# Two tiles of the first expert computed from the rows of five of six chunks, in an attention, MLP and mixture-of-experts kernel

## The chip, the cores and the metric

The kernel runs as one program on one core of a Trainium2 chip. The metric is the device time of one execution in microseconds, shown as the median of three runs. Profiles come from one further execution, recorded by the hardware profiler; TensorE's granted clock in them is 1.00 at 2.4 GHz and 0.50 at 1.2 GHz.

## The reference

Windowed attention over 4 sequences of 576 tokens (8 heads of 64), an MLP, and a mixture of eight experts with one expert for each token:

```python
x = attention(q, k, v)                       # 2304 x 512
h = x @ w_in                                 # 512 -> 2048
x = (h * np.tanh(softplus(h))) @ w_out       # 2048 -> 512
logits = x @ w_gate                          # 8 experts
e_idx = np.argmax(logits, axis=1)
gate_w = softmax(logits)[np.arange(N), e_idx]
eom = 1.0 / (1.0 + np.exp(-(x @ w_output_gate)))
for e in range(E):
    mask = e_idx == e
    h = np.maximum(x[mask] @ w1[e], 0.0)     # 512 -> 1024
    ye = h @ w2[e]                           # 1024 -> 512
    out[mask] = gate_w[mask, None] * eom[mask, e, None] * ye
```

## The kernel before

**Precision.** Every large product is made of three: each operand is split into a rounded part and a rest (`_hi`, `_lo`, type float32r), and hi x hi, lo x hi and hi x lo are added up in PSUM. So weights and activations each need a rounding copy and a subtraction before TensorE can use them. ScalarE rounds weights (`w1_hi`, `w2_hi`, L623 to 635), POOL subtracts for w1 (`split_w1`, L1121), VectorE for w2 (`split_w2`, L993).

**First phase.** The 2304 tokens go through attention and MLP in six chunks of 384 tokens, one round of 16 steps for each (`round_` on every engine). In step st TensorE makes one slice of the first layer (`gemm1`, 12 matmuls, L397), and two steps later (`LAG`) the second layer's part of it (`gemm2`, 9 matmuls, L413). Between the two, VectorE clamps, ScalarE makes four activations (L669 to 678), VectorE multiplies and rounds (`make_g`, L818) and POOL subtracts (`subtract_g`, L1092). The attention of the next chunk and the routing of the chunk before stand in fixed steps of the same round, so the order on every engine is written out by hand. In the last round there is no attention left to do; the routing of the fifth chunk comes at steps 3 to 10 (`LAST_TURN_AT` and the following, L64): its rows are transposed, the logits made, the expert of each row found, its place in that expert's list worked out (`positions`, L885) and the rows scattered to DRAM by POOL's indirect DMA (`dispatch`, L1097). Places are counted in order of tokens, so after five chunks the list of each expert in DRAM is final as far as it goes. The first 128 places of every list are filled with empty rows at the start, whose id is out of bounds for the write of the output.

**Passage.** After the last round the sixth chunk goes through the same routing with nothing beside it: TensorE's part is L532 to 543, VectorE's L957 to 967 and, for the table of counts that steers all loops of the second phase, L969 to 990. The table holds for each expert its number of tiles, the number of tiles before it and where its last tile starts (count - 128, so that the last tile overlaps the one before).

**Second phase.** Each expert's list is worked off in tiles of 128 rows. SP loads a tile (`x_row`), TensorE transposes it (`transpose_x`, L545), VectorE splits it (`x_tile`, L1000: rounding copy, copy of gate and id, subtraction), TensorE multiplies it with w1 in two halves of 12 matmuls (`first_product`, L551), VectorE applies the maximum with 0 (`relu`, L1008), TensorE transposes the result (`transpose_hidden`, L564), VectorE splits it (`hidden_tile`, L1014), TensorE multiplies it with w2 (`second_product`, L570, 24 matmuls), VectorE scales it (`y_tile`, L1023) and POOL writes it out by an indirect DMA (`write_tile`, L1128). The order on TensorE is staggered (L583):

```python
def expert_round(t, e, own, nxt):
    first_product(t + 1, nxt)
    transpose_x(t + 2)
    second_product(t, e, own)
    transpose_hidden(t + 1)
```

**Weights and memory.** `w_hi` and `w_lo` hold 16 pieces: first the MLP's, later two experts' at a time (four pieces of w1, four of w2, by parity). `stage` takes w1 of the next expert, `stage_w2` its w2. Most of the second phase's buffers share memory with the first phase's (`phase1` and `phase2`), so the order in which they are listed says which of them can be written in the last round. Expert 0's w1 is loaded before the last round (L733) and rounded and split after it; its w2 is loaded by SP after the last first-layer product (L325 to 328).

Of the kernel before, what the change touches and what calls it, by code (L numbers as in the profile page):

```python
# [84 lines left out]
def build(nc, pack, masks, eye, tri, small, gates, sel, w_in, w_out, w1, w2, out):  # L85
# [5 lines left out]
    with ctx:  # L91
# [17 lines left out]
        table = sb("table", [1, 3 * NE], I32)  # L109
# [28 lines left out]
        cnt = sb("cnt", [1, 4, NE], F32, phase1)  # L138
# [7 lines left out]
        phase2 = ExitStack()  # L146
        stage_w2 = sb("stage_w2", [P, STAGES, PIECE], F32, phase2)
        x_row = sb("x_row", [P, ROW], F32, phase2)
        xe_hi = sb("xe_hi", [P, D], F32R, phase2)
        xe_lo = sb("xe_lo", [P, D], F32R, phase2)  # L150
        he = sb("he", [P, FE], F32, phase2)
        heT_hi = sb("heT_hi", [P, FE], F32R, phase2)
        heT_lo = sb("heT_lo", [P, FE], F32R, phase2)
        y_row = sb("y_row", [P, D], F32, phase2)
        meta = sb("meta", [P, 3, 2], F32, phase2)
        phase2.close()

# [87 lines left out]
        spare_banks = [misc, ps_s[:, 0, :], ps_s[:, 1, :]]  # L245

# [22 lines left out]
        def _(sp):  # L269
# [63 lines left out]
            sp.dma_start(x_row[:, :], xs[0:P, :]).then_inc(x_in, 16)  # L333

            def expert_rows(e):
# [3 lines left out]
                last_row = sp.value_load(table[0:1, bass.ds(e + 2 * NE, 1)], min_val=0, max_val=NE * CAP - P)  # L339
                with sp.If(tiles > 2):  # L340
                    with sp.Fori(1, tiles - 1) as j:
                        sp.wait_ge(xe_ready, base + j + 1)
                        sp.dma_start(x_row[:, :], xs[bass.ds(e * CAP + j * P, P), :]).then_inc(x_in, 16)
                with sp.If(tiles > 1):
                    sp.wait_ge(xe_ready, base + tiles)
                    sp.dma_start(x_row[:, :], xs[bass.ds(last_row, P), :]).then_inc(x_in, 16)
                return base + tiles
# [13 lines left out]
        def _(pe):  # L361
# [122 lines left out]
            def round_(c):  # L484
                turn_at, logits_at, join_at, ranks_at = steps_of(c)
                for st in range(NF):
# [12 lines left out]
                    if c > 0 and (st in turn_at or st in (logits_at, join_at, ranks_at)):  # L499
# [7 lines left out]
                        elif st == join_at:  # L507
                            join_parts(c - 1, misc)
                        else:
                            ranks(c - 1, misc)  # L510
                    if n >= LAG:
                        gemm2((n - LAG) // NF, (n - LAG) % NF)

# [18 lines left out]
            pe.wait_ge(ranks_read, last)  # L532
            spare = spare_banks
            turn_rows(last, 0, spare[0])
            turn_rows(last, 1, spare[1])
            pe.wait_ge(g_done, NCHUNK * NF)
            gate_logits(last, ps_h[0], [0])
            turn_rows(last, 2, spare[2])
            gate_logits(last, ps_h[0], [1, 2])
            ranks(last, ps_h[1])  # L540
            pe.wait_ge(rstep, R_SMALL * NCHUNK)
            pe.wait_ge(logits_read, NCHUNK)
            pe.matmul(ps_h[0][:, 0:NE], tri_sb[:, 1, :], before[:, 0, :], start=True, stop=True).then_inc(counts_full, 1)

            def transpose_x(t):  # L545
                pe.wait_ge(x_in, 16 * (t + 1))
                for k in range(KD):
                    mm = pe.transpose(misc[:, k * P:(k + 1) * P], x_row[:, k * P:(k + 1) * P], ident[:, :])  # L548
                mm.then_inc(tx_done, 1)

            def first_product(t, parity):  # L551
                pe.wait_ge(xe_hi_done, t + 1)
                for half in range(2):
                    for x, w in ((xe_hi, w_hi), (xe_hi, w_lo), (xe_lo, w_hi)):
                        if half == 0 and x is xe_lo:
                            pe.wait_ge(xe_ready, t + 2)
                        for k in range(KD):
                            o = parity * SET * PIECE + k * PIECE + half * 512
                            mm = pe.matmul(ps_h[half][:, :], x[:, k * P:(k + 1) * P], w[:, o:o + 512],  # L559
                                           start=(k == 0 and x is xe_hi and w is w_hi),  # L560
                                           stop=(k == KD - 1 and x is xe_lo))
                mm.then_inc(e1_done, 1)
# [25 lines left out]

            pe.wait_ge(counts_read, 1)
            transpose_x(0)  # L590
            pe.wait_ge(w1_lo, KD)
            first_product(0, 0)
            transpose_x(1)
            transpose_hidden(0)
            pe.wait_ge(table_ready, 1)
            def expert(e, own, last):
# [3 lines left out]
                with pe.If(tiles > 1):  # L600
                    with pe.Fori(1, tiles) as j:
                        expert_round(base + j - 1, e, own, own)
                if last:
                    second_product(base + tiles - 1, e, own)
                else:
                    pe.wait_ge(w1_lo, KD * e + 2 * KD)
                    expert_round(base + tiles - 1, e, own, 1 - own)
# [9 lines left out]
        def _(act):  # L617
# [19 lines left out]
            def fetch_w1(e, waits):  # L637
                for q in range(KD):
                    if waits:
                        act.wait_ge(w1_lo, KD * (e - 1) + q + 1)  # L640
                    act.dma_start(stage[:, q, :], w1[bass.ds(e * D + q * P, P), :]).then_inc(w1_staged[q], 16)

# [59 lines left out]
            def round_(c):  # L702
                for st in range(NF):
                    n = c * NF + st
                    G = NG * (c + 1) + st // 2
                    if c > 0 and st == LAG:
                        if c == 1:
                            act.wait_ge(padded, 16 * NE)
# [9 lines left out]
                    if c > 0 and st == steps_of(c)[2] + 1:  # L718
                        soft(c - 1)

# [12 lines left out]
            fetch_w1(0, False)  # L733
# [13 lines left out]
            fetch_w1(2, True)  # L747
            w2_hi(1)
            fetch_w2(2)
            act.wait_ge(table_ready, 1)  # L750

            def expert_weights(e, more):
                base = act.value_load(table[0:1, bass.ds(e + NE - 1, 1)], min_val=1, max_val=N // P + NE)
                act.wait_ge(e1_done, base)
                w1_hi(e)
                act.wait_ge(e2_done, base)
                w2_hi(e)
                if more:
                    fetch_w1(e + 1, True)
# [8 lines left out]
        def _(dve):  # L768
# [131 lines left out]

            def round_(c):
                for st in range(NF):
# [51 lines left out]
            dve.wait_ge(zeroed, 5)  # L954
            for c in range(NCHUNK):
# [7 lines left out]
            find_top(last, ps_h[0])  # L963
# [3 lines left out]
            positions(last, ps_h[1], CHOOSE + GATES)  # L967

            tc = 0  # L969

            def link(ins):
                nonlocal tc
                tc += 1
                ins.then_inc(table_step, 1)
                dve.wait_ge(table_step, tc)

# [257 lines left out]
```

## Time and profile before

| what | value |
|---|---|
| three runs | 826.74, 825.18, 827.73 us; median 826.74 |
| profiled execution | 827.01 us, its span 825.2 us, mean granted clock 0.983 |
| TensorE matmul busy | 784.5 us (95% of the span), 4432 instructions |
| VectorE, ScalarE, POOL busy | 515.8, 393.0, 254.5 us |
| DMA | 78.78 MB, mean 95 GB/s |
| chain that ended last | PE 92%, DVE 2%, ACT 2%, issue 1%, DMA 1%, POOL 1% |

PE is TensorE's matmul, PEld its load of weights, DVE is VectorE, ACT ScalarE, POOL GpSimd, SP SyncE. The span runs from the first to the last instruction; the time of the execution has some 2 us around it. Times inside the trace are microseconds from the span's start. An idle time stands with what ended it, read from semaphore events.

### The profile page before, as it was taken

How to read it: one execution, taken by the hardware profiler on the slowest of the kernel's cores; microseconds unless marked ns; L12 is line 12 of the kernel's file. 1: busy time of each engine (PE TensorE's matmuls, PEld its weight loads, DVE VectorE, ACT ScalarE, POOL GpSimd, SP SyncE). 2: the span in 40 equal slices, each digit the busy share in tenths (PEclk: the TensorE clock that was granted, in tenths of full speed). 3: DMA queues.
4: the chain of work that ended last, by engine and by line, in shares of the span. 5: the costliest groups of instructions: out<-in, count | busy, mean ns of one | idle time of the engine just before them, and what ended most of it. 6: DMA issues, size and time to landing. Idle time of an engine off the chain costs nothing.

```text
span 825.2 us, 13119 instructions
## 1 busy us (share of the span) xinstructions
PE 784.5 (95%) x4432; PEld 661.8 (80%) x4433; DVE 515.8 (63%) x1089; ACT 393.0 (48%) x946; POOL 254.5 (31%) x193
## 2 busy tenths in 40 slices
PE   5799999999999999999999999759999999999995
PEld 4688888888888888888888989537888888888883
DVE  5666665567556765675566343457676767767752
ACT  5588666666666666556655555612212113113000
POOL 5466421113211311131113213433505054154100
PEclk9999999999999999999999999869999999999998
DMA  9931111112111211121101201248273546644110
GB/s 333 357 100 36 36 37 36 36 35 75 37 36 36 75 36 36 36 75 36 36 1 56 86 1 40 102 155 306 94 237 98 195 140 191 203 140 140 52 38 25
DMA packets 33633, 78.78 MB, mean 95 GB/s; under 512 B 3920, under 2 KB 4720, under 8 KB 33584
## 3 DMA queue, kind: packets, MB, share of 16 engines
q1 hardware_dynamic: 18096, 36.06, 14.1%
q10 hardware_dynamic: 12368, 31.82, 11.5%
q0 software_dynamic: 3120, 10.26, 3.2%
q8 instruction: 29, 0.48, 0.2%
q14 instruction: 20, 0.16, 0.1%
HBM read 65.75 MB, written 12.37 MB: 95 GB/s over the span
## 4 chain that ended last, share of the span: by engine, by line
PE 92%; DVE 2%; ACT 2%; issue 1%; DMA 1%; POOL 1%; DVEq 0%; POOLq 0%
PE acc L423 24%; PE ps_h L408 24%; PE ps_h L559 15%; PE acc L578 14%; PE ps_s L373 4%; PE misc L392 2%; PE acc L567 2%; PE ps_s L385 2%; PE misc L548 1%; PE misc L434 1%; PE acc L392 1%; PE acc L385 1%; PE misc L450 0%; DMA stage<-in_pack 0%; ACT probsT L667 0%
## 5 line engine op out<-in xcount | busy, mean ns | idle before, releaser
L1094 POOL TENSOR_TENSOR g_lo<-u_sb,g_hi 128x384 fp32r<-128x384 f32 x96 | 96.8, 1009 | 338.5 <-DVE g_hi L826 338.3
L408 PE MATMUL ps_h<-xT_hi,w_hi 128*128 128x384 f32 x384 | 133.7, 348 | 1.2 <-DVE xT_lo L809 1.2
L408 PE MATMUL ps_h<-xT_hi,w_lo 128*128 128x384 f32 x384 | 129.8, 338 | 0.0
L408 PE MATMUL ps_h<-xT_lo,w_hi 128*128 128x384 f32 x384 | 129.7, 338 | 0.0
L672 ACT ACTIVATE u_sb<-u_sb 128x384 f32<-128x384 f32 x96 | 50.3, 524 | 165.6 <-DVE u_sb L815 165.6
L423 PE MATMUL acc<-w_hi,g_hi 128*128 128x512 f32 x288 | 120.0, 417 | 0.9 <-POOL g_lo L1094 0.9
L423 PE MATMUL acc<-w_hi,g_lo 128*128 128x512 f32 x288 | 113.2, 393 | 0.0
L423 PE MATMUL acc<-w_lo,g_hi 128*128 128x512 f32 x288 | 113.1, 393 | 0.0
L815 DVE TENSOR_SCALAR u_sb<-ps_h 128x384 f32<-128x384 f32 x96 | 53.5, 558 | 92.0 <-PE ps_h L408 92.0
L1126 POOL TENSOR_TENSOR w_lo<-stage,w_hi 128x1024 f32 (+1 forms) x32 | 75.7, 2396 | 35.9 <-ACT w_hi L627 26.3
L627 ACT ACTIVATE w_hi<-stage 128x1024 f32 (+1 forms) x32 | 31.6, 1048 | 112.4 <-issue 92.7
L821 DVE SCALAR_TENSOR_TENSOR u_sb<-u_sb,ps_h 128x384 f32<-128x384 f32 x96 | 53.0, 552 | 45.0 <-ACT u_sb L678 44.2
L408 PEld LDWEIGHTS ps_h<-xT_hi,w_hi 128*128 128x128 f32 x384 | 72.8, 190 | 3.9 <-issue 1.5
L408 PEld LDWEIGHTS ps_h<-xT_lo,w_hi 128*128 128x128 f32 x384 | 72.9, 190 | 2.3
L408 PEld LDWEIGHTS ps_h<-xT_hi,w_lo 128*128 128x128 f32 x384 | 72.6, 189 | 0.0
L578 PE MATMUL acc<-w_hi,heT_hi 128*128 128x512 f32 x168 | 68.1, 405 | 1.9 <-DVE heT_lo L1020 1.9
L423 PEld LDWEIGHTS acc<-w_hi,g_hi 128*128 128x128 f32 x288 | 54.1, 188 | 19.1 <-issue 3.1
L1132 POOL DMA_INDIRECT out<-y_row,id_out x21 | 20.8, 991 | 155.3 <-DVE y_row L1028 154.3
L578 PE MATMUL acc<-w_hi,heT_lo 128*128 128x512 f32 x168 | 66.3, 394 | 0.0
L578 PE MATMUL acc<-w_lo,heT_hi 128*128 128x512 f32 x168 | 66.2, 394 | 0.0
L423 PEld LDWEIGHTS acc<-w_hi,g_lo 128*128 128x128 f32 x288 | 54.1, 188 | 12.0
L423 PEld LDWEIGHTS acc<-w_lo,g_hi 128*128 128x128 f32 x288 | 54.2, 188 | 8.3
(149 smaller groups left out, 1452.9 us busy)
## 6 DMA issues: line engine op xcount, KB each, us to landing
stage<-in_w ACTq DMA_DIRECT2D x32, 512.0 KB, 6.0
stage<-in_pack SPq DMA_DIRECT2D x43, 352.0 KB, 3.0
stage_w<-in_w ACTq DMA_DIRECT2D x28, 512.0 KB, 4.3
x_row<-dispatched_x SPq DMA_DIRECT2D x22, 258.0 KB, 2.7
w_loaded<-in_w_in SPq DMA_DIRECT2D x8, 512.0 KB, 7.8
w_loaded<-in_w_out SPq DMA_DIRECT2D x8, 512.0 KB, 7.8
dispatched_x<-x2T SPq DMA_DIRECT2D x8, 258.0 KB, 5.8
stage_w<-in_w SPq DMA_DIRECT2D x4, 512.0 KB, 5.3
```

Of the source, the lines that this page charges most:

```text
L373: mm = pe.matmul(ps_s[0:QP, odd, pair * P:(pair + 1) * P], qk[d, pair * QP:(pair + 1) * QP], qk[d, K_OFF + pair * P:K_OFF + (pair + 1) * P ...
L385: mm = pe.transpose(to, probs_place(G)[:, h, :], ident[0:QP, 0:QP])
L408: mm = pe.matmul(ps_h[f % 2][:, 0:CHUNK], w[:, o:o + P], x[:, c % 2, k, :], start=(k == 0 and w is w_hi and x is xT_hi), stop=(k == KD - 1 ...
L423: mm = pe.matmul(acc[t][:, :], g[:, n % RING, t * P:(t + 1) * P], w[:, o:o + D], start=(f == 0 and g is g_hi and w is w_hi), stop=(f == NF ...
L559: mm = pe.matmul(ps_h[half][:, :], x[:, k * P:(k + 1) * P], w[:, o:o + 512], start=(k == 0 and x is xe_hi and w is w_hi), stop=(k == KD - ...
L578: mm = pe.matmul(acc[0][:, :], x[:, k * P:(k + 1) * P], w[:, o:o + 512], start=(k == 0 and x is heT_hi and w is w_hi), stop=(k == FE // P ...
L627: nc.scalar.activation(w_hi[:, bass.ds((e % 2) * SET * PIECE + q * PIECE, PIECE)], stage[:, q, :], ACT.Copy).then_inc(w_hi_done, 1)
L672: nc.scalar.activation(u, u, ACT.Exp).then_inc(u_ready, 1)
L815: nc.vector.tensor_scalar(u_sb[:, n % RING, :], ps_h[n % 2][:, 0:CHUNK], H_MAX, None, ALU.min).then_inc(h_clamped, 1)
L821: nc.vector.scalar_tensor_tensor(out=u, in0=u, scalar=1.0, in1=ps_h[n % 2][:, 0:CHUNK], op0=ALU.subtract, op1=ALU.mult, reverse0=True).the ...
L1094: nc.gpsimd.tensor_tensor(g_lo[:, n % RING, :], u_sb[:, n % RING, :], g_hi[:, n % RING, :].bitcast(F32), ALU.subtract).then_inc(g_lo_done, 1)
L1126: nc.gpsimd.tensor_tensor(w_lo[:, at], stage[:, q, :], w_hi[:, at].bitcast(F32), ALU.subtract).then_inc(w1_lo, 1)
```

## The change

Two tiles (`AHEAD_TILES`) of the first expert, places 0 to 255 of its list as filled by five chunks, are loaded, transposed and split in steps 13 and 15 of the last round (`X_AT`). The first expert's w1 is rounded and split in steps 6 to 12 and its w2 loaded through `stage` and half of it split in steps 9 to 15, each piece as soon as the MLP's weights in its place are used up. In the passage TensorE makes both first products between the routing steps of the sixth chunk (the second into the `ps_s` banks), then the first tile's second product. The expert resumes at the place where its list ended after five chunks (at most 256): the table gets a fourth row with that place, and its tile count is made for what is left. Loop indices of all tiles move by one, the empty rows cover places 128 to 255 of the first list too, and the second phase's buffers are laid out anew.

```diff
+AHEAD_TILES = 2
+W1_HI_AT = {6: 0, 7: 1, 9: 2, 10: 3}
+W1_LO_AT = {7: 0, 8: 1, 11: 2, 12: 3}
+W2_LOAD_AT = {9: 0, 10: 1, 13: 2, 14: 3}
+W2_HI_AT = {13: 0, 14: 1}
+W2_LO_AT = {14: 0, 15: 1}
+X_AT = {13: 0, 15: 1}
...
+            for t in range(1, AHEAD_TILES):
+                sp.dma_start(xs[t * P:(t + 1) * P, :], pad_rows).then_inc(padded, 16)
...
-            sp.wait_ge(h_ready, NCHUNK * NF)
-            for q in range(KD):
-                sp.dma_start(stage_w2[:, q, :].rearrange("p (k d) -> p k d", k=2),
-                             w2[q * 2 * P:(q + 1) * 2 * P, :].rearrange("(k p) d -> p k d", p=P)).then_inc(w2_staged[q], 16)
+            sp.wait_ge(dispatched, 16 * NT * last)
+            for t in range(AHEAD_TILES):
+                if t > 0:
+                    sp.wait_ge(xe_ready, t + 1)
+                sp.dma_start(x_row[:, :], xs[t * P:(t + 1) * P, :]).then_inc(x_in, 16)
             sp.wait_ge(dispatched, 16 * NT * NCHUNK)
-            sp.dma_start(x_row[:, :], xs[0:P, :]).then_inc(x_in, 16)
...
+                second = sp.value_load(table[0:1, bass.ds(e + 3 * NE, 1)], min_val=0, max_val=AHEAD_TILES * P)
...
+                    if c == last and st in X_AT:
+                        pe.wait_ge(ranks_read, last)
+                        transpose_x(X_AT[st])
                     if n >= LAG:
                         gemm2((n - LAG) // NF, (n - LAG) % NF)
...
+            pe.wait_ge(xe_ready, AHEAD_TILES + 1)
+            turn_rows(last, 0, spare_banks[0])
+            turn_rows(last, 1, spare_banks[1])
+            gate_logits(last, acc[0], [0])
+            turn_rows(last, 2, spare_banks[2])
+            gate_logits(last, acc[0], [1, 2])
+            pe.wait_ge(g_done, NCHUNK * NF)
+            pe.wait_ge(w1_lo, KD)
+            pe.wait_ge(xe_hi_done, 1)
+            first_half(0, 0, 0, h_banks, *xe[0])
+            ranks(last, acc[2])
+            first_half(0, 0, 1, h_banks, *xe[0]).then_inc(e1_done, 1)
+            pe.wait_ge(rstep, R_SMALL * NCHUNK)
+            pe.matmul(acc[1][:, 0:NE], tri_sb[:, 1, :], before[:, 0, :], start=True, stop=True).then_inc(counts_full, 1)
+            pe.wait_ge(xe_hi_done, 2)
+            first_half(1, 0, 0, s_banks, *xe[1])
+            pe.wait_ge(ranks_read, NCHUNK)
+            pe.wait_ge(counts_read, 1)
+            transpose_hidden(0)
+            first_half(1, 0, 1, s_banks, *xe[1]).then_inc(e1_done, 1)
+            pe.wait_ge(logits_read, NCHUNK)
+            second_product(0, 0, 0)
+            transpose_x(2)
+            transpose_hidden(1)
             pe.wait_ge(table_ready, 1)
...
+            def first_w2_load(q):
+                act.wait_ge(w1_lo, q + 1)
+                act.dma_start(stage[:, q, :].rearrange("p (k d) -> p k d", k=2),
...
+                    if c == last:
+                        if st in W1_HI_AT:
+                            q = W1_HI_AT[st]
+                            act.wait_ge(h_ready, last * NF + (q // 2 + 1) * QUARTER)
+                            w1_hi(0, [q])
+                        if st in W2_LOAD_AT:
+                            first_w2_load(W2_LOAD_AT[st])
+                        if st in W2_HI_AT:
+                            act.wait_ge(h_ready, last * NF + 3 * QUARTER)
+                            first_w2_hi(W2_HI_AT[st])
...
             act.wait_ge(h_ready, NCHUNK * NF)
-            w1_hi(0, range(KD - 1))
+            first_w2_hi(2)
+            first_w2_hi(3)
             for t in range(NT):
                 copy_rows(last, t)
-            w1_hi(0, [KD - 1])
             soft(last)
-            w2_hi(0)
-            act.wait_ge(x_in, 16 * 2)
-            fetch_w1(1, True)
+            fetch_w1(1, w2_lo)
             w1_hi(1)
+            act.wait_ge(table_ready, 1)
             fetch_w2(1)
...
+                    if c == last and st in X_AT:
+                        x_tile(X_AT[st], X_AT[st], *xe[X_AT[st]])
...
+            known = rt[0:1, 5, 0, 0:1]
+            nc.vector.tensor_scalar(cnt[:, 4, 0:1], known, float(AHEAD_TILES * P), None, ALU.min)
+            nc.vector.tensor_scalar(cnt[:, 5, 0:1], known, float(AHEAD_TILES * P), float(-P), ALU.min, ALU.add).then_inc(zeroed, 1)
...
-            split_w2(0, range(KD))
-            x_tile(0, 0)
             relu(0)
-            x_tile(1, 1)
...
+            link(nc.vector.tensor_tensor(cnt[:, 6, :], cnt[:, 0, :], cnt[:, 5, :], ALU.subtract))
...
             hidden_tile(0)
+            relu(1, s_banks)
+            x_tile(2, 2, *xe[0])
+            y_tile(0)
+            hidden_tile(1)
...
+                    if c == last and st in W1_LO_AT:
+                        split_w1(0, [W1_LO_AT[st]])
+                    if c == last and st in W2_LO_AT:
+                        first_w2_lo(W2_LO_AT[st])
...
-            split_w1(0, range(KD - 1))
+            first_w2_lo(2)
+            first_w2_lo(3)
+            pool.wait_ge(x_in, 16 * AHEAD_TILES)
             dispatch(last)
-            split_w1(0, [KD - 1])
             split_w1(1)
+            write_tile(0)
```

`first_w2_hi` and `first_w2_lo` are the rounding copy (ScalarE) and the subtraction (POOL) of one piece of w2 from `stage`; `first_half` is one half of `first_product` with its operands and bank as arguments.

## Rows read from the trace of the kernel before

**Rows 1.** Windows: stretch; length, busy PE, PEld, DVE, ACT, POOL; clock, DMA share, GB/s.

```profile
440.00:520.00 80.00, 80.00 (x427) 71.73 (x426) 34.89 (x102) 43.55 (x90) 24.04 (x24) 1.00 0.14 51
...
530.00:540.00 10.00, 1.68 (x7) 1.43 (x6) 8.26 (x35) 4.21 (x6) 4.21 (x4) 0.51 0.18 69
...
600.00:700.00 100.00, 100.00 (x482) 81.75 (x481) 71.05 (x115) 23.43 (x24) 33.04 (x19) 1.00 0.52 167
```

**Rows 2.** Chain of waits, last round to third tile: start us, us, what.

```profile
492.66 0.22 PE misc L464 x2
...
525.22 0.45 PE misc L434 x4
...
530.07 0.22 DVE logits L849
...
537.74 3.20 DMA dispatched_x<-rows,pos_i
...
540.96 2.62 DMA x_row<-dispatched_x
...
545.67 8.13 PE ps_h L559 x24
...
556.27 1.19 issue
557.45 7.40 PE ps_h L559 x24
...
571.76 5.61 PE ps_h L559 x24
577.37 0.44 PE misc L548 x4
577.80 5.58 PE acc L578 x24
583.39 0.87 PE acc L567 x8
```

**Rows 3.** Timeline, end of the last round: start, us, engine, line, operation [idle before <-releaser].

```profile
518.49 0.53 ACT L672 ACTIVATE u_sb<-u_sb 128x384 f32<-128x384 f32 x1 [1.86 <-DVE u_sb L815]
...
520.81 0.55 DVE L821 SCALAR_TENSOR_TENSOR u_sb<-u_sb,ps_h 128x384 f32<-128x384 f32 x1 [2.35 <-ACT u_sb L678]
...
521.83 0.99 POOL L1094 TENSOR_TENSOR g_lo<-u_sb,g_hi 128x384 fp32r<-128x384 f32 x1 [3.13 <-DVE g_hi L826]
...
522.88 0.50 PE L423 MATMUL acc<-w_hi,g_hi 128*128 128x512 f32 x1 [0.90 <-POOL g_lo L1094]
```

**Rows 4.** Timeline of ScalarE: DMA issues and roundings of weights.

```profile
449.52 2.43 ACTq L641 DMA_DIRECT2D stage<-in_w  x4
...
520.68 2.94 ACT L627 ACTIVATE w_hi<-stage 128x1024 fp32r<-128x1024 f32 x3
```

**Rows 5.** Timelines of POOL and VectorE, 692 to 708 us.

```profile
692.79 9.49 POOL L1126 TENSOR_TENSOR w_lo<-stage,w_hi 128x1024 f32 x4 [6.69 <-ACT w_hi L627]
...
697.62 2.34 DVE L1034 COPY meta<-meta 128x2 f32<-128x2 f32 x1
```

**Rows 6.** Single lines: count, ns min/median/max, first and last start.

```profile
L1004 DVE COPY meta<-x_row x22: 157/160/1604, 545.4 to 804.2; 128x2 f32<-128x2 f32 x22
...
L997 DVE TENSOR_TENSOR w_lo<-stage_w,w_hi x32: 1210/1218/3362, 537.0 to 776.1; 128x1024 f32 x28, 128x1024 fp32r<-128x1024 f32 x4
```

**Rows 7.** Windows of one microsecond, columns as in rows 1.

```profile
530.00:531.00 1.00, 0.03 (x1) 0.00 (x0) 0.79 (x5) 0.00 (x0) 0.00 (x0) 0.62 0.00 0
...
550.00:551.00 1.00, 1.00 (x4) 0.79 (x3) 0.00 (x0) 0.00 (x0) 0.00 (x0) 0.64 0.00 0
...
810.00:811.00 1.00, 0.00 (x0) 0.00 (x0) 0.97 (x2) 0.00 (x0) 0.88 (x1) 1.00 0.00 0
```

**Rows 8.** SP's branch behind its value loads; landing of the tile loads.

```profile
L340 SPq COMPARE_BRANCH  x8: 34/42/50, 543.7 to 757.4; - x8
...
DMA to landing us min/median/max: 2.5/2.7/5.9
```

More of the change, by code:

```diff
@@ L108, in build @@
         smalls = sb("smalls", [P, small.shape[1]])
-        table = sb("table", [1, 3 * NE], I32)
+        table = sb("table", [1, 4 * NE], I32)
         id_out = sb("id_out", [P, 1], I32)
@@ L510, in round_, with transpose_x @@
                             ranks(c - 1, misc)
+                    if c == last and st in X_AT:
+                        pe.wait_ge(ranks_read, last)
+                        transpose_x(X_AT[st])
                     if n >= LAG:
                         gemm2((n - LAG) // NF, (n - LAG) % NF)
+            def transpose_x(t):
+                pe.wait_ge(x_in, 16 * (t + 1))
+                for k in range(KD):
+                    mm = pe.transpose(misc[:, k * P:(k + 1) * P], x_row[:, k * P:(k + 1) * P], ident[:, :])
+                mm.then_inc(tx_done, 1)
             scores(0)
@@ L530, in _ @@
                 gemm2(last, f)
[L532 to L549, printed above, removed]
+            def first_half(t, parity, half, banks, hi, lo):
+                for x, w in ((hi, w_hi), (hi, w_lo), (lo, w_hi)):
+                    if half == 0 and x is lo:
+                        pe.wait_ge(xe_ready, t + 2)
+                    for k in range(KD):
+                        o = parity * SET * PIECE + k * PIECE + half * 512
+                        mm = pe.matmul(banks[half], x[:, k * P:(k + 1) * P], w[:, o:o + 512],
+                                       start=(k == 0 and x is hi and w is w_hi),
+                                       stop=(k == KD - 1 and x is lo))
+                return mm
@@ L551, in first_product @@
             def first_product(t, parity):
                 pe.wait_ge(xe_hi_done, t + 1)
[L553 to L561, printed above, removed]
@@ L601, in expert @@
                     with pe.Fori(1, tiles) as j:
-                        expert_round(base + j - 1, e, own, own)
+                        expert_round(base + j, e, own, own)
                 if last:
-                    second_product(base + tiles - 1, e, own)
+                    second_product(base + tiles, e, own)
                 else:
                     pe.wait_ge(w1_lo, KD * e + 2 * KD)
-                    expert_round(base + tiles - 1, e, own, 1 - own)
+                    expert_round(base + tiles, e, own, 1 - own)
             with pe.Fori(0, NE // 2 - 1) as pair:
@@ L962, in _ @@
                                       ).then_inc(x2T_ready, 1)
-            find_top(last, ps_h[0])
+            find_top(last, acc[0])
             for part in range(3):
@@ L1064, in _ @@
                     with dve.Fori(1, tiles) as j:
-                        beside(base + j)
+                        beside(base + j + 1)
             tiles = dve.value_load(table[0:1, NE - 1:NE], min_val=1, max_val=N // P)
@@ L1070, in _ @@
                 with dve.Fori(0, tiles - 1) as j:
-                    beside(base + j)
-            y_tile(base + tiles - 1, last=True)
+                    beside(base + j + 1)
+            y_tile(base + tiles, last=True)
         @block.gpsimd
@@ L1095, in subtract_g, with split_w1, first_w2_lo @@
                                         ALU.subtract).then_inc(g_lo_done, 1)
+            def split_w1(e, pieces=range(KD)):
+                for q in pieces:
+                    at = bass.ds((e % 2) * SET * PIECE + q * PIECE, PIECE)
+                    pool.wait_ge(w_hi_done, e * SET + q + 1)
+                    nc.gpsimd.sem_inc(turns, 1)
+                    nc.gpsimd.tensor_tensor(w_lo[:, at], stage[:, q, :], w_hi[:, at].bitcast(F32), ALU.subtract).then_inc(w1_lo, 1)
+            def first_w2_lo(q):
+                at = slice((KD + q) * PIECE, (KD + q + 1) * PIECE)
+                pool.wait_ge(w_hi_done, KD + q + 1)
+                nc.gpsimd.tensor_tensor(w_lo[:, at], stage[:, q, :], w_hi[:, at].bitcast(F32), ALU.subtract).then_inc(w2_lo, 1)
             def dispatch(c):
@@ L1119, in _ @@
             subtract_g(NCHUNK * NF - 1)
-            def split_w1(e, pieces=range(KD)):
-                for q in pieces:
-                    at = bass.ds((e % 2) * SET * PIECE + q * PIECE, PIECE)
-                    pool.wait_ge(w_hi_done, e * SET + q + 1)
-                    nc.gpsimd.sem_inc(turns, 1)
-                    nc.gpsimd.tensor_tensor(w_lo[:, at], stage[:, q, :], w_hi[:, at].bitcast(F32), ALU.subtract).then_inc(w1_lo, 1)
             def write_tile(t):
```

141 lines of the change are left out of this document (76 added, 65 removed).

## The prediction

> **What bounds the kernel now.** The stage windows come first: they show which engine has no room in which stretch [rows 1]. In the last round of the MLP (440 to 520 us) and in the expert stage (600 to 700 us) TensorE is busy for the whole stretch at full clock, while no other compute engine passes 72% and DMA moves 51 and 167 GB/s. Between them lies the passage: from 530 to 540 us TensorE works 1.7 of 10 us, at a granted clock of 0.51. Only there can time be had without less TensorE work.
>
> The chain of waits through the passage says why [rows 2]. TensorE turns the last chunk's rows (525.22), the logits are read at 530.07, a run of small VectorE steps picks the experts, POOL's indirect DMA dispatches the rows (last one 537.74, landed 540.94), they are read back as the first tile (2.62), and only then comes a product, at 545.67, in 8.13 us. The second tile's first product starts at 557.45 and takes 7.40, the third's at 571.76 takes 5.61. From there a tile is a closed round of TensorE work: 5.61 + 0.44 + 5.58 + 0.87 = 12.50 us.
>
> The input's first expert has 326 rows (counted from the reference on its inputs), 273 of them in the first five chunks: three tiles before; after the change two tiles ahead and one behind for the last 70 rows. All experts have 21 tiles either way. I therefore measure the change at one point, **the start of the first product of the third tile**; what follows it is the same work.
>
> **The change part by part.** *Removed:* the wait for the dispatch ahead of the first tile, and the rounds of tiles 0 and 1 behind it. *Last round, TensorE:* four added transposes, 0.44 us, in step 13 and in step 15. They wait for loads: the first tile's rows were dispatched in step 10, three steps of 4.14 before, against 3.20 for a dispatch and 2.62 for a read; the second is asked for a step and a half before step 15. No stall. Step 13 costs 0.44; step 15's transposes fall into the 0.90 us that TensorE waits for the last g_lo [rows 3].
>
> *Last round, ScalarE:* a step lasts 4.14 us (POOL's subtraction and the 3.13 of idle ahead of it), and the four activations take 2.3 (518.49 until VectorE's next step at 520.81) [rows 3]. A rounding of weights costs 0.98 (2.94 for three), a DMA issue 0.61 (2.43 for four) [rows 4]. The fullest steps (9, 10, 13, 14) come to 3.9 us, inside the step, and g_lo is ready 3.1 us before TensorE wants it: nothing. The waits put on this queue are for POOL work one or two steps older. *POOL* gets one split of 2.4 us in each of six steps beside its own 1.0: it fits. *SP* loses four weight loads and gets two tile loads and a pad; the pad and two memsets lie under the weight loads of the first 45 us: nothing, at most 0.3.
>
> *Where POOL and VectorE meet.* While POOL subtracts (four pieces of 2.37 from 692.79), a VectorE copy of two numbers takes 2.34 us and ends with a POOL piece [rows 5]; the copy of a row's gate and id takes up to 1.60 against a median of 0.16 [rows 6]. In step 15 that copy comes at about 519.6 (transposes to 518.6, clamp, cast 0.7) while POOL splits a piece of w2 from 519.1 to 521.5. The split of x then ends at 522.2, and make_g, due at 520.81 + 0.44, starts 0.95 late, the last second-layer product with it. So the turning of the rows starts at 525.22 + 0.44 + 0.95 = 526.6. Bounds: 525.7 without the hold, 529 if a whole further piece holds.
>
> *The passage.* From there to the end of the logits nothing is changed: 530.07 - 525.22 = 4.85, to 531.45. Now TensorE goes straight on: two first products in four halves 2 x 5.61 = 11.22, six small matmuls for ranks and counts 0.66 (two in 0.22 in the round, 492.66), the hidden transposes 2 x 0.87, the second product 5.58, the third tile's transposes 0.44: 19.64 at full clock. The small VectorE steps lie beside it: those for the positions under the second half, relu (1.30) under the third; the hidden split, 2.6 in all, has 2.8 under the fourth.
>
> One thing is late. The table of counts (some 2 us) runs behind relu, and POOL starts its next split 4.7 us after the positions: the table's last subtraction meets it. VectorE's subtraction of two SBUF tensors took up to 3.36 us against 1.22 [rows 6], so I let one step of the table wait 2 us, and the hidden split queued behind it comes 0.35 late for TensorE. The Trainium skill (GPSIMD Engine Reference, Key points) says that POOL shares its SBUF interfaces with VectorE, in contention with instructions in a two-port mode or with two SBUF inputs. Were copies alone held, the sum would be 0.35 lower; by that rule it is as taken.
>
> *The clock.* It is at half in the mean of 530 to 531, where TensorE had only small matmuls since 525, and rises at 550.6, inside the first product [rows 2, 7]. After the change the same logits, 16 columns wide, stand between the large matmuls, so I expect the fall as the first half starts. A first product begun at half clock took 7.40 and 8.13 against 5.61: 1.8 and 2.5 more. I take 2.1; bounds zero (no fall) and 2.5.
>
> *Value loads.* Before the second tile they stood open for 1.19 us (556.27) [rows 2], just behind a wait that had ended late. From 600 to 700 us several experts change and TensorE is busy 100.00 of 100 us [rows 1]: there the queue runs ahead of them. If the third tile is in, so it does here: zero, bound 1.19.
>
> *Added waits.* POOL's last dispatch now waits for both early tiles to be read; they are in before step 15 ends, some 17 us before the positions. ScalarE's loads for the second expert wait for the split of the first w2 (done by 529) and for the table (545); behind them stand only that expert's weights, which TensorE wants at 553.5 + 12.5 at the earliest. POOL splits them by some 552: nothing.
>
> *The third tile's load* waits for the dispatch and the table, then for four value loads on SP (three and a branch took from the issue at 540.96 to 543.7 [rows 2, 8], so some 3.2): table 545.0, issue 548.2. Landing takes 2.7 us (2.5 to 5.9) [rows 8]: 550.9, and TensorE wants it at 552.2. Hidden, with 1.3 us to spare.
>
> **Sum:** 531.45 + 19.64 + 0.35 + 2.1 = 553.5 against 571.76, a gain of 18.2. The profiled execution took 827.01 (span 825.2), 0.27 above the median of the runs; 827.01 - 18.2 = **808.8 us**.
>
> **Rivals.**
> *A: the clock never falls.* For it: TensorE idled through 810 to 811 us between large matmuls, at clock 1.00 [rows 7]. Against: the fall at 530. Gain 20.3: 806.7.
> *B: the third tile is late.* Two weight sets now load in the same stretch as the dispatch and the tile. With 5.9 us of landing it comes 1.9 late, 0.5 of the value loads stands open behind it, and the clock can fall a second time (7.40 - 5.61 = 1.8): up to 4.2, so 809 to 813.
> *C: the last round stalls.* POOL's six steps and ScalarE's four fullest overrun the step by some 0.5 each: up to 4 us, 810 to 813. Against: the 3.1 us in hand would have to go first.
> *D: one tile more.* With under 256 rows of the first expert in five chunks the change pays for a short tile, 12.5: 821. Against: 273.
> *E, slower: the clock stays low.* It stayed at half for 20 us, since TensorE's work was broken up [rows 1, 7]. If waits for relu, hidden split and tile break up the new passage too, every microsecond of its work costs another. It decides once more than 20.3 + 2.5 = 22.8 us of full-clock work runs at half clock, past the resumed tile's start; low through the first resumed round as well, it costs 19.6 + 12.5 on A's 806.7: 839. Against: the stretch holds large matmuls in a row, and one first product sufficed at 545.67.
>
> **Numbers.** Forecast 0.47, A 0.20, B 0.19, C 0.08, D 0.03, E 0.03. A change of 0.3%, 2.5 us, is about what a measurement can tell from none. All but E are faster, with 0.01 for mishaps that add up: 0.96, same 0.01, slower 0.03. The range runs from A without the hold in step 15 (805.7) to the upper ends of B and C (813): 805.5 to 813.5.
>
> **What would show it.** Right: the third tile's first product starts some 18 us earlier; four product halves stand between logits and second product, the first at half clock; the copy of gate and id in step 15 takes about 2 us; last round's steps last as before. Wrong: TensorE idle ahead of the third tile's transposes by over 1 us (B), idle before first-layer matmuls in the last round (C), 22 output writes (D), granted clock 0.5 beyond 540 us (E), or a new wait for weights at the second expert.

## The result, and the profile after

The changed kernel took **820.26 us** (median of five runs, 817.99 to 822.66) beside 827.3 us before: ratio 0.9913 with a 95% interval of 0.9893 to 0.9932. It is faster, as forecast, but by 7.0 us instead of 18.2. The profiled execution took 820.29 us (span 818.4).

The chain of waits of the changed kernel, from the last second-layer product to the resumed expert (start us, us, what), answers to [rows 2]:

```profile
526.41 2.36 PE acc L441 x9
533.53 2.90 PE ps_h L565 x12
536.78 2.90 PE ps_h L565 x12
541.94 9.61 DVE u_sb L1095
555.90 7.09 DMA x_row<-dispatched_x
565.30 5.84 PE ps_h L565 x24
571.59 5.48 PE acc L589 x24
```

The turning of the last rows starts where the first piece ends, at 528.77, and the third tile's first product at 565.30. That passage took 46.54 us before (525.22 to 571.76) and takes 36.53 now; the forecast was 26.9. Behind it the same work takes 253.1 us to the end of the span, 253.4 before. That the two agree is chance. The second products are some 0.11 us shorter (5.47 against 5.58), which brings the last of them 1.8 us forward; that last one, behind a wait of 1.89 us as before, took 7.34 us instead of 5.88, at a granted clock of 0.50 from 804.1 to 807.5. One line of the chain before, and one after:

```profile
811.15 5.88 PE acc L578 x24
```

```profile
802.90 7.34 PE acc L589 x24
```

In the middle of the first chain stand two pieces that nobody had put there: one small VectorE multiplication of 9.61 us, and a tile load of 7.09.

The windows (columns as in [rows 1]) show the rest of the kernel unharmed and the hole:

```profile
440.00:520.00 80.00, 80.00 (x426) 71.36 (x426) 40.27 (x108) 49.65 (x96) 34.84 (x28) 1.00 0.22 74
530.00:540.00 10.00, 9.89 (x60) 8.65 (x61) 5.29 (x30) 1.49 (x3) 2.12 (x3) 1.00 0.32 114
550.00:560.00 10.00, 6.17 (x18) 4.93 (x19) 6.00 (x11) 2.64 (x3) 1.46 (x1) 0.66 0.61 234
...
552.00:553.00 1.00, 0.00 (x0) 0.00 (x0) 0.92 (x4) 0.00 (x0) 0.00 (x0) 0.50 0.00 0
...
558.00:559.00 1.00, 1.00 (x6) 0.78 (x5) 0.00 (x0) 0.38 (x1) 0.00 (x0) 0.84 1.02 383
```

The old hole is filled: TensorE works 9.89 of the 10 us from 530 to 540 (1.68 before) at full clock. The new one lies around 550. The timelines of the engines (start, us, engine, line, operation, in brackets the idle time before and who ended it) show what happens there:

```profile
521.74 2.11 DVE L954 COPY meta<-x_row 128x2 f32<-128x2 f32 x1
...
541.62 0.29 DVE L1094 TENSOR_REDUCE cnt<-u_sb 1x8 f32<-1x144 f32 x1
541.94 9.60 DVE L1095 TENSOR_TENSOR u_sb<-cnt,smalls 1x64 f32<-1x64 f32 x1
551.58 0.21 DVE L1096 TENSOR_REDUCE cnt<-u_sb 1x8 f32<-1x64 f32 x1
...
552.29 0.67 DVE L1053 CAST heT_hi<-acc 128x512 fp32r<-128x512 f32 x1
...
542.14 9.32 POOL L1163 TENSOR_TENSOR w_lo<-stage,w_hi 128x1024 fp32r<-128x1024 f32 x4
...
552.40 1.95 ACTq L687 DMA_DIRECT2D stage_w<-in_w  x4
554.39 1.94 ACTq L672 DMA_DIRECT2D stage<-in_w  x4
...
553.84 0.76 PE L589 MATMUL acc<-w_hi,heT_hi 128*128 128x512 f32 x1 [7.48 <-DVE heT_lo L1055]
...
563.03 0.66 PE L538 MATMUL misc<-ident,x_row 128*128 128x128 f32 x4 [1.39 <-DMA x_row<-dispatched_x]
...
565.30 1.18 PE L565 MATMUL ps_h<-w_hi,xe_hi 128*128 128x512 f32 x4 [0.75 <-issue]
```

The table's multiplication of 64 numbers (L1095) starts 0.2 us before POOL begins its row of four remainder pieces, and ends 0.1 us after the row does. The hidden split stands behind the table on VectorE's queue, so TensorE sits idle for 7.48 us. In that idle time the granted clock falls to 0.5 (at 551.5) and stays there until 558.3, so the second product takes some 7.8 us instead of 5.58. The table also releases ScalarE's eight weight loads of 512 KB each (four of L687, and four of L672 behind them on the queue): they go out from 552.4, while SP needs until 555.90 for its value loads before it asks for the third tile, which therefore lands among them, in 7.09 us.

### The profile page after: what moved, and what is told of

Same layout as the page of the kernel before. It is cut to its first block, busy times and chain, and to the rows that moved or that the text cites. A ratio compares the mean times of both kernels' runs of the same rounds, so it can differ in the third digit from the quotient of the medians.

```text
span 818.4 us, 13142 instructions
## 1 busy us (share of the span) xinstructions
PE 783.1 (96%) x4432; PEld 661.0 (81%) x4433; DVE 523.2 (64%) x1090; ACT 393.7 (48%) x946; POOL 263.7 (32%) x197
## 4 chain that ended last, share of the span: by engine, by line
PE 92%; DVE 4%; ACT 1%; DMA 1%; issue 1%; SPq 0%; POOL 0%; DVEq 0%; POOLq 0%
PE acc L441 25%; PE ps_h L426 24%; PE ps_h L565 14%; PE acc L589 14%; PE ps_s L391 4%; PE misc L410 2%; PE acc L578 2%; PE ps_s L403 2%; DVE u_sb L1095 1%; PE misc L538 1%; DMA x_row<-dispatched_x 1%; PE misc L452 1%; PE acc L410 1%; PE acc L403 1%; PE misc L468 0%
```

## The experiments

**POOL's row behind the table.** One wait is added, so that the row and the table no longer meet:

```diff
             dispatch(last)
+            pool.wait_ge(table_ready, 1)
             split_w1(1)
```

> POOL waits for the table before it splits the second expert's w1. Measured from the turning of the last chunk's rows to the third tile's first product, the passage took 36.5 us in the changed kernel. Theory (POOL's four pieces in a row hold VectorE's multiplication of two SBUF tensors in the table, 9.6 us, and everything behind it): the multiplication takes 0.2 us, the table is ready 13.9 us after the turning instead of 23.6, the passage takes 24 to 27 us, the time is 808 to 811 us. Rival 1 (the 9.6 us belong to the instruction itself or to the dispatch beside it): it still takes about 9.6, passage 36 to 37, time 820. Rival 2 (the third tile's landing of 7.1 us among weight loads is what counts): the multiplication is short, but the passage stays above 32 us, time 816 or more.

Measured 814.28 us (813.36 to 814.98), ratio 0.9861 (0.9842 to 0.988): 11.4 us off the kernel before beside it, where the change alone took 7.0 off. The timeline, its fourth line from the chain:

```profile
543.39 0.22 DVE L1095 TENSOR_TENSOR u_sb<-cnt,smalls 1x64 f32<-1x64 f32 x1
...
544.64 9.47 POOL L1163 TENSOR_TENSOR w_lo<-stage,w_hi 128x1024 fp32r<-128x1024 f32 x4 [1.09 <-DVE table L1099]
...
545.78 0.69 DVE L1055 TENSOR_TENSOR heT_lo<-acc,heT_hi 128x512 fp32r<-128x512 f32 x1
...
549.65 6.34 DMA x_row<-dispatched_x
...
556.04 0.66 PE L538 MATMUL misc<-ident,x_row 128*128 128x128 f32 x4 [2.79 <-DMA x_row<-dispatched_x]
```

The multiplication takes 0.22 us and TensorE's wait for the hidden split is gone. The hidden split now runs beside POOL's row and takes its usual 0.69 us: its first operand is in PSUM. The hold is shown as the cause of the 7.48 us. The passage takes 29.7 us, not the 24 to 27 expected: the tile's load still falls among the weights (6.34), and in this profile the first product's first half ran in part at half clock, which cost some 1.5 us.

**Gaps between POOL's pieces.** POOL waits for its own piece before it begins the next:

```diff
-            split_w1(1)
+            for q in range(KD):
+                pool.wait_ge(w1_lo, KD + q)
+                split_w1(1, [q])
```

> POOL waits for the end of each piece of the second expert's w1 before it starts the next one, so the four pieces no longer stand in a row in its pipe. Theory (a row of pieces holds VectorE for all of the row): the multiplication in the table is let in after one piece, 2.0 to 2.6 us instead of 9.6, one more step of the table can wait for a second piece, the passage takes 27 to 30 us instead of 36.5. Rival (VectorE waits until POOL has no more work, gap or not): about 9.6 again, passage 36 to 38.

Measured 817.55 us (one run). Timeline:

```profile
543.55 2.68 DVE L1095 TENSOR_TENSOR u_sb<-cnt,smalls 1x64 f32<-1x64 f32 x1
...
546.51 2.23 DVE L1097 TENSOR_SCALAR cnt<-cnt 1x8 f32<-1x8 f32 x1
...
548.97 2.33 DVE L1099 CAST table<-cnt 1x32 int32<-1x32 f32 x1
...
546.35 2.37 POOL L1163 TENSOR_TENSOR w_lo<-stage,w_hi 128x1024 fp32r<-128x1024 f32 x1 [0.20 <-POOL w_lo L1163]
```

With 0.20 us between pieces, a held step gets in at the next gap. But three steps of the table were held by one piece each, where two at most were expected, and TensorE still waited 4.79 us; the passage took 35.3 us, not 27 to 30. Some 1.5 us of it are not the hold's: the first half ran in part at half clock here (4.44 us, 2.90 in the changed kernel).

**A longer row.** POOL makes the same four pieces once more ahead of the row, in a place of `w_lo` that the second expert's w2 overwrites later, so eight stand in a row:

```diff
+            for q in range(KD):
+                at = slice(SET * PIECE + q * PIECE, SET * PIECE + (q + 1) * PIECE)
+                pool.wait_ge(w_hi_done, SET + q + 1)
...
+                nc.gpsimd.tensor_tensor(w_lo[:, (SET + KD + q) * PIECE:(SET + KD + q + 1) * PIECE], stage[:, q, :], w_hi[:, at].bitcast(F32), ALU.subtract)
             split_w1(1)
```

> The changed kernel in which GpSimd writes the four remainder pieces of the second expert's first weights twice, eight pieces in a row without a gap instead of four (9.3 us more of it; the values stay). Theory (a step of VectorE's that reads SBUF is held until GpSimd's row ends, however long the row is): the table's multiplication takes 18.5 to 19.3 us (after: 9.60), TensorE waits 16 to 17.5 us for the hidden rows' split (after: 7.48), time 828 to 831 us. Rival (a held step is let in after a bounded time, near 9.6 us, and the row's length matters no further): the multiplication stays near 9.6 us, another step may be held by the rest, time 820 to 826 us.

Measured 828.31 us (one run), as the theory said, and above all nine runs of the kernel before beside it (824.57 to 827.39). Timeline:

```profile
541.83 18.79 DVE L1095 TENSOR_TENSOR u_sb<-cnt,smalls 1x64 f32<-1x64 f32 x1
...
542.03 9.32 POOL L1227 TENSOR_TENSOR w_lo<-stage,w_hi 128x1024 fp32r<-128x1024 f32 x4
551.31 9.22 POOL L1163 TENSOR_TENSOR w_lo<-stage,w_hi 128x1024 fp32r<-128x1024 f32 x4
...
562.91 0.77 PE L589 MATMUL acc<-w_hi,heT_hi 128*128 128x512 f32 x1 [16.66 <-DVE heT_lo L1055]
```

One piece holds for 2.2 to 2.7 us, four for 9.60, eight for 18.79: in the passage the hold lasts as long as the row, with no bound in this range.

**Which steps are held.** The constant factor is copied to PSUM first, so that the multiplication has one SBUF input:

```diff
-cnt[:, 1:2, :].to_broadcast([1, NE, NE]), pre, ALU.mult
+cnt[:, 1:2, :].to_broadcast([1, NE, NE]), misc[0:1, 0:NE * NE].rearrange("p (e k) -> p e k", e=NE), ALU.mult
```

> The constant factor of the table's multiplication is read from PSUM, so that this instruction has one SBUF input; POOL's four pieces stand in a row beside it as before. Theory (only instructions with two SBUF inputs wait for the whole row of POOL's pieces, copies and scalings with one SBUF input wait for one piece at most): the multiplication takes 0.2 to 0.4 us instead of 9.6; the scaling two lines on takes up to 2.4; the last addition, with two SBUF inputs, then waits for the rest of the row, and the table is ready within 1 us of when it was (some 23 us after the turning). Rival (what waits is any VectorE instruction that comes while POOL holds the row): the multiplication takes about 9 us again.

Measured 819.97 us (one run). Timeline:

```profile
543.42 0.21 DVE L1097 TENSOR_TENSOR u_sb<-cnt,misc 1x64 f32<-1x64 f32 x1
543.66 0.21 DVE L1098 TENSOR_REDUCE cnt<-u_sb 1x8 f32<-1x64 f32 x1
543.90 9.06 DVE L1099 TENSOR_SCALAR cnt<-cnt 1x8 f32<-1x8 f32 x1
...
543.62 9.31 POOL L1165 TENSOR_TENSOR w_lo<-stage,w_hi 128x1024 fp32r<-128x1024 f32 x4
```

The hold moved to the scaling of eight numbers two steps later, an instruction with one SBUF input. That two SBUF inputs are needed for a hold of the whole row is refuted. The multiplication itself ended as the row began (543.63 and 543.62), so this run does not show it inside the row; in the changed kernel it had started just as long, 0.20 us, before the row, and was held. The reduce between them ran inside POOL's row in 0.21 us. The Trainium skill (Advanced Engine Details and Errata, VectorE Performance Modes) says that GpSimd and VectorE instructions in a two-port mode block each other, and lists source and destination in SBUF among that mode's conditions: the held scaling here and the held cast of the run with gaps agree with it, and so does the hidden split, which reads PSUM and was not held. Here the block lasted 9.06 us. The held multiplication, with two SBUF inputs, is the other case of the rule that the prediction names.

**The tile's load ahead of the weights.** ScalarE waits for the third tile before its loads:

```diff
+            act.wait_ge(x_in, 16 * (AHEAD_TILES + 1))
             act.wait_ge(table_ready, 1)
             fetch_w2(1)
```

> ScalarE issues the second expert's w2 and the third expert's w1 only when the third tile is in. Theory (the 7.1 us of the tile's landing are eight weight loads of 512 KB in flight): landing 2.5 to 3.0 us, no wait of TensorE ahead of the third tile's transposes, passage 34 to 35 us instead of 36.5, since the hold of 9.6 us stays. Rival (the landing is long for another reason, such as rows just written): landing stays near 7, passage 36.5.

Measured 821.3 us (one run). TensorE no longer waits for the third tile; the weights then meet the fourth, as one line of the timeline shows:

```profile
573.14 0.66 PE L538 MATMUL misc<-ident,x_row 128*128 128x128 f32 x4 [2.06 <-DMA x_row<-dispatched_x]
```

Its time lies among those of the changed kernel (817.99 to 822.66). The passage took 36.3 us, but 1.55 of them are the first half, partly at half clock here (4.45 us against 2.90); without that it comes to some 34.8, as expected. What is gained there is lost to the next tile, which meets the weights instead.

**Both waits.**

> Both edits, POOL's wait for the table and the third tile ahead of the weights. Theory (two costs, hold and landing, the second partly behind the first): passage 24 to 25 us, 12 less than the changed kernel's 36.5, TensorE without a wait from the logits to the third tile, time 807 to 809 us. If only the hold counted: the same as with POOL's wait alone. If the landing did: most of the gain is seen with the tile first alone.

Measured 811.58 us (811.01 to 812.79), ratio 0.983 (0.981 to 0.985). Three rows of its chain:

```profile
540.57 5.54 DMA dispatched_x<-rows,pos_i
...
549.59 2.67 DMA x_row<-dispatched_x
554.62 6.89 DMA x_row<-dispatched_x
```

One row of its timeline:

```profile
552.31 0.66 PE L538 MATMUL misc<-ident,x_row 128*128 128x128 f32 x4 [1.08 <-DMA x_row<-dispatched_x]
```

The third tile lands in 2.67 us, as forecast for the change, and its first product starts at 554.61. The passage takes 26.5 us, above the 24 to 25 expected, and the time lies above the 807 to 809. That it meets the 26.9 of the prediction is luck. In this profile the clock stayed at 1.00 (the prediction has 2.1 us for a fall), while TensorE still waited 1.08 us for the third tile and 0.77 for the value loads (the prediction has zero for both): the last dispatch lands only at 546.11, and SP's value loads behind it take until 549.59. The fourth tile (6.89) still costs 1.10 us of waiting.

**Step 15 without POOL's piece.** `W2_LO_AT = {14: 0}`; the second piece is split behind the round.

> The split of the second piece of w2 moves from step 15 to the end of the last round; nothing else changes. Theory (that split holds the copy of gate and id in step 15, and with it the last second-layer product): the copy takes 0.16 us instead of 1.8 to 2.1, and the turning of the last rows starts 0.9 to 1.0 us earlier after the round's first product (75.7 to 75.9 us instead of 76.7). Rival (the last round is longer for another reason, such as ScalarE's or POOL's added work): the copy is short, but the round stays at 76.5 us or more.

Measured 819.31 us (one run): the copy took 0.16 us, and the last round 76.0 us instead of 76.73. The hold of the copy in step 15 is shown; it cost the round 0.73 us, a little under the 0.95 that the prediction took.

**Together.** Both waits, step 15, `fetch_w1(2)` behind `w2_hi(1)` and the fourth tile, and SP's value loads ahead of its wait for the dispatch:

> All edits together: POOL's split of the second expert's w1 waits for the table; the second expert's w2 waits for the third tile and the third expert's w1 for the fourth; the split in step 15 is moved; SP makes its value loads ahead of the wait for the dispatch. Theory (each of these waits was paid): from the turning to the third tile's first product 23 to 25 us instead of 36.5, no wait for the third or fourth tile above 0.3 us, the round 0.9 us shorter, time 806 to 809 us. Rival (the dispatch of the last chunk sets the third tile's time whatever stands behind it): the third tile still comes late by 1 us or more, time 810 to 812.

Measured 808.39 us (806.41 to 811.01), ratio 0.9771 (0.9748 to 0.9794): as much as was forecast for the change itself, by edits that the forecast did not have. The third tile is no longer waited for, the fourth still for 1.00 us. The profiled execution, the slowest of five, has a passage of 27.5 us, not the 23 to 25 expected: its first half ran at half clock (5.31 us).

**The place of the buffers.** The last round began at 449.87 us before and at 452.04 after. The changed table is 32 bytes longer, and all buffers of the first phase lie 32 bytes further. The kernel *before* with `table = sb("table", [1, 4 * NE], I32)` and nothing else:

> The kernel before with 32 bytes more in the table, unused, so that every buffer behind it in SBUF moves by 32 bytes as it does in the changed kernel. The changed kernel came to its last round 2.1 us later (452.0 against 449.9), in five profiles of five, though nothing of the change stands there. Theory (the place of the first phase's buffers sets it): the last round's first product starts at 451.5 to 452.2. Rival (the two memsets, the pad and the waits at the start cost it): 449.7 to 450.1. Second question: the second product of a tile took 5.58 us before and 5.47 in the changed kernel; if the same shift does that, it shows here too, and the time is the same as before within 1 us.

Measured 823.3 us (one run; before beside it 824.37 to 828.52): last round from 451.78, first product 5.45 to 5.47 instead of 5.61. So 1.9 of the 2.2 us come from the place, not from the added operations. The changed kernel with `spare = sb("spare", [P, 8])` in front of the first phase:

> The changed kernel with 32 unused bytes put in front of the first phase's buffers, so that every buffer behind them lies 32 bytes further. Theory (a matmul's stationary operand is read faster from a buffer at a multiple of 64 bytes than from one 32 bytes beside it): the buffers of the first phase and the tile's rows come to a multiple of 64 bytes, the hidden rows come off it. So the last round starts near 449.9 us as before the change (after: 452.0), the first product takes 5.45 to 5.5 us (after: 5.61) and the second 5.58 (after: 5.47); time 817 to 818.5 us. Rival (the 2.1 us come from the rows padded or the operations added in the rounds): the last round starts at 452, the products stay, time 820.

Measured 819.14 us (819.05 to 820.9), ratio 0.9926 (0.9912 to 0.9941), not told apart from the changed kernel by its time; but the last round starts at 450.35, the first product takes 5.50 and the second 5.59, so each moved in the direction expected. The best kernel with both shifts (`rest` 8 numbers longer as well) and with the second expert's w2 loaded in two steps:

> The best kernel so far (808.39 us) with three edits: all three groups of buffers at a multiple of 64 bytes, and the second product's weights of the second expert loaded in two steps, two pieces behind the third tile and two behind the fourth. Theory: last round from 449.4 us (808.39's: 451.43), about 20 rounds shorter by 0.14 us each, the fourth tile's wait of 1.00 us gone: 2.1 + 2.8 + 1.0 off, 802 to 804 us. Rival (the place of a buffer does not set a product's rate): 807 to 808.5 us.

Measured **805.72 us** (804.16 to 806.2), ratio 0.9756 (0.9742 to 0.9771): above the 802 to 804 expected. No tile is waited for any more, and the passage (chain) takes 24.3 us:

```profile
524.32 2.35 PE acc L442 x9
531.42 2.84 PE ps_h L566 x12
...
544.03 5.60 PE acc L590 x24
550.95 5.68 PE ps_h L566 x24
...
563.54 5.47 PE ps_h L566 x24
```

But its last round starts at 450.56, not 449.4, and the second product stays at 5.60 us. One more try put the hidden rows at a multiple of 128 bytes (`rest` another 16 numbers longer):

> The best kernel so far (805.72 us) with the hidden rows' buffers 64 bytes further, so that they come from 64 past a multiple of 128 bytes to a multiple of 128; nothing else is changed. Theory (in the expert stage a stationary operand is read at the full rate from a multiple of 128 bytes only: single products of 389 ns there, 394 at 64 past it, 396 at 32 and 96): the second product's matmuls take 389 ns instead of 394 and the second product 5.46 to 5.48 us instead of 5.60, about 20 of them in the expert stage, 2.4 us off: 802.5 to 804 us. Rival (the rate follows from something else than the place of these buffers): the second product stays at 5.60 us, 805.5 to 806 us.

Measured 806.02 us (805.86 to 807.62), second product 5.57 to 5.60: the theory of 128 bytes fell. Single matmuls, one row of the changed kernel's second product and one of this kernel's (ns min/median/max, first and last start):

```profile
L589 PE MATMUL acc<-w_lo,heT_hi x168: 389/389/628, 554.4 to 809.6; 128*128 128x512 f32 x168
```

```profile
L590 PE MATMUL acc<-w_lo,heT_hi x168: 390/393/404, 546.0 to 795.2; 128*128 128x512 f32 x168
```

Both have the hidden rows at a multiple of 128. What is left is a table of medians without a rule for its last lines (the buffers' places by their order and sizes in the kernels):

| stationary operand at | first product (xe) | second product (heT) |
|---|---|---|
| 32 past a multiple of 64 bytes | 395 to 396 ns (before, after) | 394 to 396 ns (before, shifted after) |
| a multiple of 64 | 389 to 390 ns (four kernels) | 389 ns (after, shifted before); 392 to 394 ns (the last two) |

## Why the prediction was wrong, point by point

**Direction and mechanism** were right: the idle time of the passage was filled by the first two tiles, and no stretch outside it lost more than the last round's 1.38 us and the 2.17 us of its start, told below.

**The failed step** is one term of the sum: "I let one step of the table wait 2 us". It waited 9.4 (9.60 against 0.22). The meeting of table and row was foreseen, with almost its moment (the multiplication was held, not the last subtraction). Its length was taken from a copy that was let in after one piece of a row of four (2.34 us, [rows 5]) and from a subtraction of 3.36 us ([rows 6]), which had met a single piece of POOL's (2.47 us from 539.06) with none behind it. The row of [rows 5] stands in the loop over experts and takes its addresses from registers. The changed kernel's loop still lets a copy in after one piece, as a row of POOL's timeline and one of VectorE's show:

```profile
685.66 9.48 POOL L1163 TENSOR_TENSOR w_lo<-stage,w_hi 128x1024 f32 x4 [6.74 <-ACT w_hi L658]
...
690.49 2.33 DVE L1069 COPY meta<-meta 128x2 f32<-128x2 f32 x1
```

The trace shows no gap between the loop's four pieces either, so what lets a step in there and not in the passage stays open; that the addresses make the difference was not tried. In the passage a gap of 0.20 us let a step in, and without one it was held for the whole row. The upper bound, the whole row of 9.49 in [rows 5], stood in the trace and was left out of the range.

**What hung on it.** The hidden split came 7.48 us late instead of 0.35, +7.1. In that idle time the clock fell, and more than half of the second product ran at half clock: +2.2, in no term. The late table also brought the tile's load among eight weight loads: 1.39 us of wait where 1.3 to spare were forecast. The value loads stood open for 0.75, not zero, behind that late wait, as the bound (1.19) allowed. With both waits added the tile was still 1.08 us late, behind the dispatch, whose landing the prediction did not time. Against these, the clock did not fall in the first product's first half (2.90 us): -2.1. Sum 9.3, of 9.6 measured.

**Rivals.** A was right about the first half in this profile (2.90 us). In the eleven profiles of its variants it held in four; in the seven others the first half ran in part at half clock, in 4.28 to 5.31 us where the chain has it. Whether the clock falls there differs between profiles, by 1.4 to 2.4 us, and why was not tried. The row that spoke for A, an idle TensorE at clock 1.00 near the end, did not stand either: behind that same wait the clock fell in the changed kernel and in five of its eleven variants, where the last product took 7.34 to 7.43 us, against 5.75 to 5.88 in the six others. B named the right transfer and the right wait (tile over 1 us late, value loads behind it, a second fall of the clock), for a cause of its own that is real: with the row moved away the tile still came 2.79 us late. C did not happen (no added idle time in the last round), D neither. E's sign, clock 0.5 beyond 540 us, appeared for 6.8 us after the hold, and for 3.4 at the last product.

**Last round.** Forecast 1.39 us longer, measured 1.38 (75.35 to 76.73, from the round's start to the turning); the copy in step 15 took 2.11 us as taken. The close agreement is partly luck: the hold cost 0.73 instead of 0.95, and the place of the buffers, in no term, adds 0.2 (75.54 in the shifted kernel before, against 75.35). Its start 2.17 us later was in no term: 1.9 of it is the place of the buffers. Passage +9.6, start +2.2 and the tail -0.3 make up the 11.5 us between 808.8 and the profiled 820.29. Two readings of the prediction were loose, and neither moves the sum: the clock's mean from 530 to 531 us is 0.62 and not half (it is 0.51 from 530 to 540), and its step of 4.14 us is 4.12 by the two rows that it names.

## What to carry to other kernels

Price small VectorE steps beside a row of GpSimd elementwise pieces at up to the length of the whole row (in this kernel's loop it was one piece), and if one of them is on the path, let GpSimd wait for it: one wait was worth some 4.4 us here (11.4 against 7.0, each beside its own runs of the kernel before). Do the same on the DMA side: ask for a small load with a deadline before a batch of large ones without, and look at the next small load too, since the collision moves there. When an edit changes the size of any buffer, compare single matmul durations before and after: what lies behind it has moved. Before two profiles are compared by one stretch, look at the granted clock in it: here it differed between profiles of the same work.

## What the runs showed that was not expected

- A VectorE step of 0.22 us was held for 9.60 us by four GpSimd pieces without a gap and for 18.79 by eight; with gaps of 0.20 us three steps were held for 2.2 to 2.7 us each. In the loop over experts a row without a visible gap held a step for one piece.
- 32 bytes of unused memory changed the expert stage's first product from 5.61 to 5.47 us and the last round's start by 1.9 us. What sets the second product's 389 or 394 ns at multiples of 64 bytes stays open.
- A 258 KB tile load landed in 2.67 us alone and in 5.9 to 7.6 us among weight loads.
